# Two-stage MLP: sums alone on GpSimd, both low parts of the second stage's weights on VectorE, output weights a pair ahead

**Profile.** One profiled execution on the slowest core, in us unless ns is written; L12 is line 12 of the kernel. 1 busy time (PEld: TensorE's weight loads), 2 busy tenths in 40 slices (PEclk: granted clock), 3 DMA queues, 4 the chain that ended last, 5 costly groups with the idle time before them and its releaser, 6 DMA issues.

```text
span 1020.4 us, 19255 instructions
## 1 busy us (share of the span) xinstructions
PE 963.4 (94%) x6991; PEld 914.5 (90%) x6991; DVE 712.3 (70%) x1129; ACT 491.0 (48%) x1023; POOL 339.5 (33%) x287
## 2 busy tenths in 40 slices
PE   8889999999999999999987789998999998999996
PEld 7888999998999999999977779997999997999995
DVE  5887875865766757666448577788767888856654
ACT  6756454444444454454343565445554445445431
POOL 4665300001200021000045285466554483555510
PEclk9999999999999999999989999999999999999998
DMA  8921312013111032010210411221532321422202
GB/s 169 278 74 38 92 37 56 13 42 93 39 26 42 17 97 59 14 48 2 95 46 1 147 42 62 63 83 42 167 102 66 93 70 44 142 63 62 63 21 83
DMA packets 126032, 71.26 MB, mean 70 GB/s; under 512 B 61668, under 2 KB 115448, under 8 KB 125944
## 3 DMA queue, kind: packets, MB, share of 16 engines
q1 hardware_dynamic: 121800, 69.02, 23.9%
q10 hardware_dynamic: 4144, 1.03, 0.7%
HBM read 60.60 MB, written 9.44 MB: 69 GB/s over the span
## 4 chain that ended last, share of the span: by engine, by line
PE 79%; DVE 10%; issue 4%; ACT 3%; DMA 2%; POOL 2%; SPq 0%; DVEq 0%; ACTq 0%
PE banks L1509 22%; PE banks L1417 18%; PE banks L1403 16%; PE banks L1525 14%; DVE pos L1119 2%; PE banks L1384 2%; PE banks L1368 2%; PE banks L1360 1%; PE banks L1346 1%; DVE tops L1155 1%; PE banks L1355 1%; DVE g1lo L1126 1%; DMA xn<-x_scratch 1%; PE banks L1372 1%; PE banks L1389 1%
## 5 line engine op out<-in xcount | busy, mean ns | idle before, releaser
L1509 PE MATMUL banks<-tops,wst 128*128 128x384 f32 x1512 | 273.3, 338 | 7.2 <-DVE g2f L1181 5.6
L1509 PEld LDWEIGHTS banks<-tops,wst 128*128 128x128 f32 x1512 | 268.1, 191 | 10.9 <-DVE g2f L1181 5.9
L1525 PE MATMUL banks<-wo,g 128*128 128x512 f32 x648 | 159.3, 399 | 14.4 <-DVE yacc L1213 8.5
L1525 PEld LDWEIGHTS banks<-wo,g 128*128 128x128 f32 x648 | 123.2, 192 | 40.9 <-DVE yacc L1213 10.2
L1417 PE MATMUL banks<-g1hi,W_front 128*128 128x288 f32 x640 | 146.5, 305 | 1.7 <-DVE g1lo L1126 1.7
L1403 PE MATMUL banks<-xhi,W_front 128*128 128x288 f32 x640 | 144.9, 303 | 3.3 <-ACT neg L829 3.3
L1119 DVE SCALAR_TENSOR_TENSOR pos<-neg,coef,pos 128x288 f32<-128x288 f32 x128 | 82.1, 641 | 88.0 <-ACT neg L829 87.7
L828 ACT ACTIVATE pos<-banks 128x288 f32<-128x288 f32 x128 | 52.1, 407 | 131.6 <-PE banks L1403 131.4
L1403 PEld LDWEIGHTS banks<-xhi,W_front 128*128 128x128 f32 x640 | 108.5, 191 | 4.2 <-issue 3.4
L1417 PEld LDWEIGHTS banks<-g1hi,W_front 128*128 128x128 f32 x640 | 107.8, 190 | 4.3 <-issue 2.1
L835 ACT ACTIVATE g1hi<-pos 128x288 fp32r<-128x288 f32 x128 | 56.5, 441 | 99.3 <-DVE pos L1119 98.9
(11 more groups left out here) (154 smaller groups left out, 1837.5 us busy)
## 6 DMA issues: line engine op xcount, KB each, us to landing
wst_raw<-in_moe_w_gate_dram SPq DMA_DIRECT2D x36, 256.0 KB, 3.3
wst_raw<-in_moe_w_val_dram SPq DMA_DIRECT2D x36, 256.0 KB, 4.2
wo_raw<-in_moe_w_out_dram SPq DMA_DIRECT2D x36, 256.0 KB, 2.9
x_scratch<-xbuf SPq DMA_DIRECT2D x8, 576.0 KB, 3.5
xn<-x_scratch SPq DMA_DIRECT2D x3, 1536.0 KB, 7.5
out_dram<-yacc SPq DMA_DIRECT2D x18, 256.0 KB, 2.0
vwin<-in_v_dram SPq DMA_DIRECT2D x90, 51.0 KB
W_raw<-in_moe_w_in_dram SPq DMA_DIRECT2D x16, 256.0 KB, 5.4
```

The source lines that it names most:

```text
L1509: last = pe.matmul(bank[:, 0:TH], w, x, start=starts and t + j == 0, stop=(t == 1 and j == 2), skip_group_check=not starts)
L1525: last = pe.matmul(y_b[r % 2][:, :], g, wo[:, c, w, :], start=(c == 0 and j == 0), stop=(c == 1 and j == 2))
```

**Starting point.**

| | before |
|---|---|
| median of 3 runs | 1021.2 us |
| the profiled execution, its span | 1022.47 us, 1020.4 us |
| busy share of the span: TensorE, VectorE, ScalarE, GpSimd | 94%, 70%, 48%, 33% |
| 629 to 652 us, inside the first block of the second MLP | TensorE 23.00, VectorE 17.84, GpSimd 11.30 us busy |
| 571 to 592 us and 592 to 606 us, start of the second MLP | TensorE 15.43 and 11.15 us busy; clock 0.84 and 1.00 |
| 697.5 to 714 us, change to the second block | TensorE 12.11, VectorE 14.40 us busy |
| 842.5 to 859 us, change to the third block | TensorE 12.34, VectorE 14.77 us busy |
| 996 to 1020.4 us, end | TensorE 15.44 us busy, clock 0.86 |
| one pair inside a block (72 + 12 matmuls of 384 columns, 36 of 512) | 22.85 us |
| low part of one half of the weights, 128x1792: VectorE, GpSimd | 2.02 us, 4616 ns mean |

**Reference program.**

```
x   = attention(q, k, v)          # 4 x 8 heads, 576 tokens, 64 wide; pooled part + local part
h   = x @ w_in                    # (2304, 512) @ (512, 2048)
x2  = (max(h, 0) + alpha * min(h, 0)) @ w_leaky
xn  = x2 / sqrt(mean(x2 * x2) + 1e-6) * rms_g
g   = xn @ w_gate                 # (2304, 512) @ (512, 1536)
val = xn @ w_val
out = (silu(g) * val) @ w_out     # (2304, 1536) @ (1536, 512)
```

**Change tried.** GpSimd no longer forms the low part of the value weights; VectorE forms both low parts, each in one instruction of 128x1792. GpSimd's sums of squares and of tokens are cut into narrower instructions, and it sums the weights of pair 1 right after those of pair 0 and the tokens of block 0. The second set of weight buffers moves to the front region, so the load of pair 1's weights waits for chunk 10 of the last first-MLP block and not for its end. Output weights have two buffers, are loaded a pair ahead, and their high and low parts are made inside the pair and not behind its end. The low parts of token combinations 2 to 6 stand elsewhere in VectorE's list, and TensorE does the first product of pair 0 before the last output step of the first MLP.

```diff
...
@@ -105,9 +105,9 @@
 
 
 
-    SQ0, SUM0, MS0, ROOT0, RINV0, SCALE0 = 1, 5, 6, 7, (7, 8), (9, 10)
-    WHI0, WLO0 = (8, 9), 10
-    TOPS0 = {12: (0,), 13: (1,), 14: (2,), 15: (3,)}
+    SQ0, SUM0, MS0, ROOT0, RINV0, SCALE0 = 1, 4, 5, 6, (7, 8), (9, 9, 10, 11)
+    WHI0, WLO0 = (8, 9), 12
+    TOPS0 = {13: (0,), 14: (1, 2), 15: (3,)}
     TOPS0_END = (4, 5, 6)
 
     qf = q.rearrange("b h s d -> (b h) s d")
...
@@ -134,13 +134,13 @@
         loaded.close()
         front_raw = ExitStack()
         wst_raw = [sb("wst_raw0", [P, 2, 2, WST], f32, front_raw)]
-        sb("tops_place", [P, NS, 2, 2 * TH], f32, front_raw)
-        wo_raw = sb("wo_raw", [P, 2, 2, DM], f32, front_raw)
+        sb("tops_place", [P, 4, 2, 2 * TH], f32, front_raw)
+        wst_raw.append(sb("wst_raw1", [P, 2, 2, WST], f32, front_raw))
         front_raw.close()
         front = ExitStack()
         wst = [sb("wst0", [P, 2, 2, WST], f32r, front)]
-        tops = sb("tops", [P, NS, 2, 2 * TH], f32r, front)
-        wo = sb("wo", [P, 2, 2, DM], f32r, front)
+        tops_front = sb("tops_front", [P, 4, 2, 2 * TH], f32r, front)
+        wst.append(sb("wst1", [P, 2, 2, WST], f32r, front))
         front.close()
         W_front = sb("W_front", [P, W_FRONT, 2, PIECE], f32r)
 
...
@@ -155,10 +155,12 @@
         pT_first = sb("pT_first", [KW, 2, TW], f32, part0)
         part0.close()
         back_raw = ExitStack()
-        wst_raw.append(sb("wst_raw1", [P, 2, 2, WST], f32, back_raw))
+        sb("tops_back_place", [P, 3, 2, 2 * TH], f32, back_raw)
+        wo_raw = [sb(f"wo_raw{i}", [P, 2, 2, DM], f32, back_raw) for i in range(2)]
         back_raw.close()
         back = ExitStack()
-        wst.append(sb("wst1", [P, 2, 2, WST], f32r, back))
+        tops_back = sb("tops_back", [P, 3, 2, 2 * TH], f32r, back)
+        wo = [sb(f"wo{i}", [P, 2, 2, DM], f32r, back) for i in range(2)]
         g2 = sb("g2", [P, 2, 2, TB2], f32r, back)
         back.close()
         W_back = sb("W_back", [P, Q1 - W_FRONT, 2, PIECE], f32r)
...
@@ -512,7 +515,8 @@
                     sp.wait_ge(s_h, C1 * (NB1 - 1) + 4 + BEGUN)
                     sp.wait_ge(s_g_used, C1 * (NB1 - 1) + 3 + BEGUN)
                 elif n == 1:
-                    sp.wait_ge(s_g_used, C1 * NB1 + BEGUN)
+                    sp.wait_ge(s_h, C1 * (NB1 - 1) + 10 + BEGUN)
+                    sp.wait_ge(s_g_used, C1 * (NB1 - 1) + 10 + BEGUN)
                 else:
                     sp.wait_ge(s_up, 2 * NS * (n - 1))
                 for m, src in enumerate((w_gate, w_val)):
...
@@ -524,17 +528,18 @@
 
             def load_out(n):
                 c0 = 2 * (n % PB)
-                if n == 0:
+                if n < 2:
                     sp.wait_ge(s_g_used, C1 * NB1 + BEGUN)
                 else:
-                    sp.wait_ge(s_y, YT * n)
+                    sp.wait_ge(s_y, YT * (n - 1))
                 for c in range(2):
-                    sp.dma_start(wo_raw[:, c, 1, :], w_out[(c0 + c) * P:(c0 + c + 1) * P, :]).then_inc(s_wo_in, 16)
+                    sp.dma_start(wo_raw[n % 2][:, c, 1, :], w_out[(c0 + c) * P:(c0 + c + 1) * P, :]
+                                 ).then_inc(s_wo_in[n % 2], 16)
...
@@ -606,21 +611,23 @@
                 block1(b + 1, 0, (b + 1, 1))
             block1(B - 2, 1, (B - 1, 0))
             block1(B - 1, 0, (B - 1, 1), more=False)
+            load_block2(0)
             store_block1(B - 1, 0)
-            load_block2(0)
             load_pair(0)
+            load_pair(1)
             store_block1(B - 1, 1)
             for n in range(NP):
                 i, p = n // PB, n % PB
-                if n + 1 < NP:
+                if 0 < n < NP - 1:
                     load_pair(n + 1)
+                load_out(n)
                 if p == 0 and i + 1 < NB2:
                     load_block2(i + 1)
                 if p == 0 and i > 0:
                     store_block2(i - 1)
-                load_out(n)
             store_block2(NB2 - 1)
-            sp.wait_ge(s_y_out, 16 * YT * NB2)
+            for t in range(YT):
+                sp.wait_ge(s_y_out[t], 16 * NB2)
 
 
         @block.gpsimd
...
-                pool.tensor_tensor(wst[n % 2][:, 1, 1, :], wst_raw[n % 2][:, 1, 1, :],
-                                   wst[n % 2][:, 1, 0, :].bitcast(f32), ALU.subtract).then_inc(s_wst_lo[1], 1)
-
             def square_sums(i):
-                pool.wait_ge(s_sq, 2 * i + 1)
-                pool.tensor_tensor(ss[:, :], tf[:, 0, :], tf[:, 1, :], ALU.add).then_inc(s_ss, 1)
-                pool.wait_ge(s_ss, 3 * i + 1)
-                pool.wait_ge(s_sq, 2 * i + 2)
-                pool.tensor_tensor(ss[:, :], ss[:, :], tf[:, 2, :], ALU.add).then_inc(s_ss, 1)
-                pool.wait_ge(s_ss, 3 * i + 2)
-                pool.tensor_tensor(ss[:, :], ss[:, :], tf[:, 3, :], ALU.add).then_inc(s_ss, 1)
+
+                for t in range(1, KT):
+                    pool.wait_ge(s_sq, 2 * i + 1 + t // 2)
+                    for j in range(3):
+                        own = slice(2 * P * j, 2 * P * j + 2 * P)
+                        if t > 1:
+                            pool.wait_ge(s_ss, 9 * i + 3 * (t - 2) + j + 1)
+                        pool.tensor_tensor(ss[:, own], tf[:, 0, own] if t == 1 else ss[:, own], tf[:, t, own], ALU.add
+                                           ).then_inc(s_ss, 1)
 
             def token_sums(i):
 
-                b11, b21, b22 = t_source(0), t_source(1), t_source(5)
+                b11, b21, b22, t3, t2, t1, t4 = (t_source(j) for j in (0, 1, 5, 2, 3, 4, 6))
                 b12 = xn[:, 0:2, TH:TB2]
                 pool.wait_ge(s_xn, KT * i + 2)
-                pool.tensor_tensor(t_source(4), b12, b11, ALU.subtract).then_inc(s_tc, 1)
+                for t in range(2):
+                    pool.tensor_tensor(t1[:, t, :], b12[:, t, :], b11[:, t, :], ALU.subtract).then_inc(s_tc, 1)
                 pool.wait_ge(s_xn, KT * i + 4)
-                pool.tensor_tensor(t_source(2), b22, b12, ALU.subtract).then_inc(s_tc, 1)
-                pool.wait_ge(s_tc, 4 * i + 1)
-                pool.tensor_tensor(t_source(3), b22, t_source(4), ALU.subtract).then_inc(s_tc, 1)
-                pool.wait_ge(s_tc, 4 * i + 3)
-                pool.tensor_tensor(t_source(6), b21, t_source(3), ALU.subtract).then_inc(s_tc, 1)
+                for t in range(2):
+                    pool.tensor_tensor(t3[:, t, :], b22[:, t, :], b12[:, t, :], ALU.subtract).then_inc(s_tc, 1)
+                for t in range(2):
+                    pool.wait_ge(s_tc, 8 * i + 1 + t)
+                    pool.tensor_tensor(t2[:, t, :], b22[:, t, :], t1[:, t, :], ALU.subtract).then_inc(s_tc, 1)
+                for t in range(2):
+                    pool.wait_ge(s_tc, 8 * i + 5 + t)
+                    pool.tensor_tensor(t4[:, t, :], b21[:, t, :], t2[:, t, :], ALU.subtract).then_inc(s_tc, 1)
 
             square_sums(0)
             weight_sums(0)
             token_sums(0)
-            weight_lo(0)
+            weight_sums(1)
             for n in range(NP):
                 i, p = n // PB, n % PB
-                if n + 1 < NP:
+                if 0 < n < NP - 1:
                     weight_sums(n + 1)
-                    weight_lo(n + 1)
                 if i + 1 < NB2 and p == 0:
                     square_sums(i + 1)
                 if i + 1 < NB2 and p == 4:
...
@@ -859,13 +866,14 @@
             def token_hi(i, j):
 
                 if i == 0:
-                    act.wait_ge(s_g_used, C1 * (NB1 - 1) + 9 + BEGUN)
+                    act.wait_ge(s_h, C1 * (NB1 - 1) + (7 if j < 4 else 13) + BEGUN)
+                    act.wait_ge(s_g_used, C1 * (NB1 - 1) + (7 if j < 4 else 12) + BEGUN)
                 else:
                     act.wait_ge(s_up, up_done(PB * i - 1, j, 1))
                 if j in (0, 1, 5):
                     act.wait_ge(s_xn, KT * i + (2, 4, 0, 0, 0, 4)[j])
                 else:
-                    act.wait_ge(s_tc, 4 * i + (2, 3, 1, 0, 4)[j - 2])
+                    act.wait_ge(s_tc, 8 * i + (4, 6, 2, 0, 8)[j - 2])
                 act.activation(t_slot(j, 0), t_source(j), ACT.Copy).then_inc(s_thi, 1)
 
             def weight_hi(n, m):
...
             def snapshot(n, which, k, m):
 
@@ -907,7 +915,6 @@
             def pair_end(n):
                 silu_of(n, 2)
                 g_hi(n, 0)
-                out_hi(n)
                 g_hi(n, 1)
 
             def pair(n):
@@ -923,6 +930,8 @@
                 snapshot(n, 0, 0, 0)
                 snapshot(n, 0, 0, 1)
                 silu_of(n, 0)
+                if n == 0:
+                    weight_hi(1, 0)
                 if later_block:
                     token_hi(i + 1, 0)
                     token_hi(i + 1, 1)
@@ -935,13 +944,15 @@
                 if later_block:
                     token_hi(i + 1, 3)
                 if more:
-                    weight_hi(n + 1, 0)
+                    if n > 0:
+                        weight_hi(n + 1, 0)
```

(159 more changed lines are left out.)

2 lines of the change are left out of this document (removed).

**Outcome.** The kernel now needs 1.5% less time.

The changed kernel takes 1006.09 us (median of 4 runs, 1004.73 to 1007.13) against 1021.15 us of the kernel before beside it (median of 4, 1019.9 to 1025.23). The ratio is 0.9845 with a 95% interval of 0.9813 to 0.9876, so 15.8 us by the ratio, with 12.7 to 19.1 us inside the interval. The profiled execution took 1007.12 us, its span is 1005.3 us, 15.1 us shorter than the span before.

What follows compares the result with a forecast made beforehand. TensorE was taken to bound the kernel inside second-MLP blocks, with gains only at the edges: 7 + 8 + 3.7 + 1 = 19.7 us, less about 1 us, giving 1002.5 us, range 996 to 1011.

Steps and rivals of the forecast that it cites:

- 7 us at the start: Start of second MLP: early load of pair 1's weights removes TensorE's wait; sums of squares still hold ScalarE; 7 us saved.
- 8 at the block changes: Both block changes, second MLP: VectorE's slowdown falls away with GpSimd's long instruction, low parts 2 to 6 move; 8 us saved.
- 4.7 at the end: Kernel end: output weights ready, low part of g about 2 us after last tile; 3.7 us saved, about 1 by clock.
- 1 lost ahead of them: Last first-MLP block: 4 us of weight low parts in one chunk cost about 1 us.
- 16 of 18 pairs stay as they are at 22.85 us: Inside second-MLP blocks: TensorE never idle, its matmuls unchanged; VectorE, busy 17.84 of 23 us, should still fit 2.02 us more.
- The feared slower end: VectorE's added 2.02 us in 17 pairs and new order delay bank release 1.5 us a pair: 1028 us; slower 0.05.
- behind more urgent work: Block changes: token low parts 2 to 6 move later in VectorE's list, counted within the 8 us saved.

**Why the prediction was right, and which terms were not.**

**The time.** 1002.5 us was forecast with a range of 996 to 1011; the kernel took 1006.1 us. The direction held and the size nearly, but the terms did not: 7 us at the start, 8 at the block changes, 4.7 at the end and 1 lost ahead of them came out as 4.7, 1.9, 0.7 and 8.7 gained. That the sum is near is luck in good part, since large errors of both signs cancelled.

**Main cause.** Two parts of the change carry it, each about half. With the load of the second MLP's first block moved ahead of a store, and nothing else, the kernel took 0.9919 of the time before (8.3 us less; 5.5 us by the stages of the trace). With the value weights' low part moved from GpSimd to VectorE, and nothing else, it took 0.9922 (8.0 us less, 8.2 us by stages). The product of the two, 0.9842, is near the changed kernel's 0.9845, because the other parts happen to cancel: weights of pair 1 loaded early give about 4 to 5 us, and token low parts placed late cost 11 to 15 us. To close that sum a gain of 8 to 10 us is left, by difference, for narrower sums, output weights made inside the pair and the other places of token low parts; it was not taken apart.

**"16 of 18 pairs stay as they are at 22.85 us": right.** Between block changes the pairs of the changed kernel take 22.85 us, with the added 2.02 us on VectorE in each. The feared slower end, VectorE releasing banks 1.5 us later in every pair, did not come.

**"About 1 us lost in the last block of the first MLP": wrong, 8.7 us were gained.** This is the step that failed most. The prediction looked at TensorE's waits in the second MLP only and passed over two swapped lines in the list of the DMA queue, which put the load of the second MLP's first tokens ahead of a store. In the kernel before, ScalarE waited 4.09 us for the tokens of block 0, TensorE stood 3.25 and 1.66 us and ran on at a lower clock. The load, once ahead of the store, started at 499.1 us and not at 503.7 us. The swap alone gave 5.5 us of this stretch. Later in the stretch TensorE stood 4.4 us and no longer 7.3 while GpSimd formed token sums, now in narrower instructions; that part was not tried alone.

**"7 us at the start of the second MLP, by the early weights of pair 1": mechanism right, size 4.7 us,** of which 1.04 us is the first product, done ahead of this stretch. With those weights late again the stretch grew from 29.52 to 35.18 us, and TensorE's 5.6 us wait was back as one of 6.59 us. As forecast, the sums of squares then held pair 1, with 2.06 us; not forecast were 3.02 us ahead of that, where ScalarE waited 2.52 us for the tokens of the next block.

**"8 us at the two block changes, as GpSimd's long instruction no longer slows VectorE": the mechanism is right, the sum 1.9 us.** The second change gained 5.5 us. With the value low part back on GpSimd the two changes were 3.5 and 4.4 us longer, and a token low part of VectorE took 4.22 us beside GpSimd's 4.29 us where it takes 0.95. The Trainium skill, page "SBUF — State Buffer", section "Who interferes with whom", has the rule: with two SBUF inputs a VectorE instruction contends with a GpSimd instruction that reads SBUF, over one shared read interface. The rows agree: VectorE ended 0.82 us after GpSimd. The first change lost 3.6 us. The prediction took it for pure gain that token low parts move "behind more urgent work" and did not ask what waits for them. The load of the next block's tokens does: it may start only when all low parts are done. It started at 720.9 us, ScalarE waited 11.1 us for it, TensorE 7.9 us, and the 48 matmuls behind took 10.91 us and not 8.33. With token low parts 5 and 6 early again the load started at 705.4 us, that wait was gone, and the kernel took 992.1 us. With the squares moved behind the silu instead, TensorE waited 10.0 us one pair later and the time was 1006.5 us, so ScalarE's order is not the cause. The second change has no block behind it to load, and it shows the gain nearly whole.

**"3.7 us and 1 us of clock at the end": wrong, 0.7 us.** The output weights are there, and their load and high part have left the end. But the prediction let the last output step start about 2 us after the output tile that ends at 1001.2 us in the kernel before, for the high and low part of g. VectorE's list holds more behind that tile. Its timeline at the end of the changed kernel:

```profile
985.40 0.69 DVE L1223 TENSOR_TENSOR yacc<-yacc,banks 128x512 f32<-128x512 f32 x1 [4.40 <-PE banks L1543]
986.78 0.69 DVE L1223 TENSOR_TENSOR yacc<-yacc,banks 128x512 f32<-128x512 f32 x1 [0.68 <-PE banks L1543]
987.38 0.55 DVE L1204 TENSOR_TENSOR g2f<-g2f,banks 128x384 f32<-128x384 f32 x1
987.85 1.22 DVE L1175 TENSOR_TENSOR wo<-wo_raw,wo 128x1024 fp32r<-128x1024 f32 x1
988.98 0.55 DVE L1191 TENSOR_TENSOR g2f<-snap,banks 128x384 f32<-128x384 f32 x1
989.44 0.55 DVE L1191 TENSOR_TENSOR snap<-snap,banks 128x384 f32<-128x384 f32 x1
990.12 0.56 DVE L1204 TENSOR_TENSOR g2f<-g2f,snap 128x384 f32<-128x384 f32 x1
990.85 1.83 DVE L1208 TENSOR_TENSOR g<-g2f,g 128x768 fp32r<-128x768 f32 x2 [0.17 <-ACT g L913]
```

The sum of the last tile stands ahead of two products, two additions and even the output weights' low part of 1.22 us. TensorE had done the pair's last product at 983.97 us, and VectorE stood idle for 4.40 us up to 985.40, so these steps were held by their place in the list more than by their data. TensorE waited 5.17 us where it had waited 5.8. That the order of these lines makes the wait is read from the trace; it wasn't tried.

**What to carry to other kernels.**

When instructions move back in an engine's list, ask not only who reads their result but who waits for their operands' buffer: a late last reader delays the next load, and here one load that came 15.5 us later than it could (720.9 against 705.4 us) cost 11 to 15 us. Read the DMA queue's list in a diff as carefully as the engines', since two swapped lines gave 5 to 8 us here. A wait that is named after one engine is tested by moving that engine's work away: if the same time returns one step later under another name, the cause lies upstream.

**What the runs showed of the hardware.**

A GpSimd instruction costs VectorE by its length, its place and what VectorE reads, and not by GpSimd's load: the same VectorE instruction of 128x768 with both inputs in SBUF took 0.95 us alone and 4.22 us when it started 0.89 us after a GpSimd instruction of 4.29 us. One of 128x384 with an input in a matmul bank took 0.54 us beside a GpSimd instruction of 4.07 us that held the next one with two SBUF inputs to 2.38 us. Length counts: one VectorE step of 128x288 (0.52 us alone) took 2.03 us beside GpSimd's sums of 128x768 and 0.70 us beside sums of 128x256. Moving one instruction a pair, 4.6 us on GpSimd and 2.02 us on VectorE, to the busier of the two engines made the kernel 8.0 us faster.

TensorE's long wait was paid for twice here: after 7.92 us idle the granted clock was 0.79 over the next 12 us, which cost 2.6 us more.
